# A fused recurrence and two-layer kernel: waits, banks and loads of its first piece rearranged

## The edit

- TensorE's first work waits for `pads` (four memsets, now on VectorE) instead of all constants; the other memsets and constants change places between VectorE and GpSimd, and each user waits for its own semaphore.
- In the first piece b and k are transposed into four other PSUM banks (`HH`, `OO`), and the two products into different banks; the first half of b is scaled after the first half of the reciprocal, with the second half behind it.
- In the second piece the second half of the reciprocal and `spreads(1)` come later.
- `weights_in` (seven loads on ScalarE's queue) is issued after the first evictions.
- The six block loads on ScalarE's queue get the semaphore `ti_loaded`; the first join waits for that one, the second for the other eight; those are issued in another order.

```diff
@@ -132,6 +132,7 @@
         solve = sem("solve")
         l_stored, a_loaded, w_stored, w_loaded = sem("l_stored"), sem("a_loaded"), sem("w_stored"), sem("w_loaded")
         init, zeroed, padded = sem("init"), sem("zeroed"), sem("padded")
+        pads, ti_loaded = sem("pads"), sem("ti_loaded")
         win_in, wout_in, gate_in, w_high, w_split = (sem("win_in"), sem("wout_in"), sem("gate_in"), sem("w_high"),
                                                      sem("w_split"))
         h_raw = sem("h_raw")
@@ -139,8 +140,8 @@
         h_made, hT_out, h_used = sem("h_made"), sem("hT_out"), sem("h_used")
         x2_out, x2_stored, x2_turned, x2T_out, lg_made, lg_out = (sem("x2_out"), sem("x2_stored"), sem("x2_turned"),
                                                                   sem("x2T_out"), sem("lg_made"), sem("lg_out"))
-        NINIT, NZERO = 21, 8
-        NLOAD = 14
+        NINIT, NPAD, NZERO = 22, 4, 7
+        NLOAD, NTURNED = 8, 6
         NS = NF // 2
 
         nat = lambda t: t.rearrange("b h t e -> t (b h) e")
@@ -158,6 +159,8 @@
         head = lambda ty, si, q2, o: 16 * ty + 4 * q2 + 2 * si + o
         pair = lambda ty, si, q2: 8 * ty + 2 * q2 + si
         solved = lambda ty, q2, o: 8 * ty + 4 * o + q2
+
+        product_bank = lambda p, ty: S1 if p else (S0, S1)[ty]
 
         PASSES = [(0, 0), (1, 0), (0, 1)]
 
@@ -267,9 +270,6 @@
 
         @block.sync
         def _(sp):
-            sp.wait_ge(init, NINIT)
-            sp.wait_ge(zeroed, NZERO)
-
             def to_blocks(p):
                 if p:
                     sp.wait_ge(a_loaded, 16 * p)
@@ -289,6 +289,9 @@
                 sp.wait_ge(solve, NSOLVE * (p + 1))
                 if p:
                     sp.wait_ge(w_loaded, NLOAD * 16 * p)
+                    sp.wait_ge(ti_loaded, NTURNED * 16 * p)
+                else:
+                    sp.wait_ge(init, NINIT)
                 sp.dma_start(wd_dram.rearrange("j y q s t -> (j y q) (s t)"),
                              lw[:].rearrange("p s t -> p (s t)")).then_inc(w_stored, 16)
                 sp.dma_start(td_dram.rearrange("j y q s t -> (j y q) (s t)"),
@@ -296,7 +299,7 @@
                 sp.wait_ge(w_stored, 32 * p + 32)
                 if p:
                     sp.wait_ge(ut_made, p)
-                for j in range(4):
+                for j in (1, 3, 0, 2):
                     to = (xf, wi)[j % 2]
                     for si in range(2):
                         q0 = HP * si + SUB * j
@@ -344,31 +347,25 @@
             load_w(0)
             load_b(0)
             load_r(0)
-            make(nc.gpsimd.memset(wa[0:C, :, D:HP], 1.0))
-            make(nc.gpsimd.memset(wa[C:P, :, D:HP], 0.0))
-            make(nc.gpsimd.memset(bk[:, :, D:HP], 0.0))
-            make(nc.gpsimd.memset(rv[:, :, D:HP], 0.0))
-            make(nc.gpsimd.memset(wr[:, :, 0:1], 0.0))
-            make(nc.gpsimd.memset(reset[:], 0.0))
-            make(nc.gpsimd.memset(reset[:, :, 0:1], 1.0))
+            make(nc.gpsimd.memset(mask[:], 1.0))
+            for half in halves:
+                make(nc.gpsimd.affine_select(out=mask[half], in_=mask[half], compare_op=ALU.is_gt, fill=0.0, base=0,
+                                             pattern=[[1, C]], channel_multiplier=-1))
             make(nc.gpsimd.memset(lw[:], 0.0))
-            make(nc.gpsimd.memset(mask[:], 1.0))
+            make(nc.gpsimd.affine_select(out=lw[:], in_=lw[:], compare_op=ALU.not_equal, fill=1.0, base=0,
+                                         pattern=[[-1, SUB], [1, SUB]], channel_multiplier=0))
+            make(nc.gpsimd.memset(sign[:], 1.0))
+            make(nc.gpsimd.memset(sign[0:C, 0:1], -1.0))
+            make(nc.gpsimd.memset(sign[C:P, 1:2], -1.0))
             make(nc.gpsimd.memset(mask16[:], 0.0))
             for q in range(4):
                 make(nc.gpsimd.memset(mask16[32 * q:32 * q + 32, q % 2, :], 1.0))
-            make(nc.gpsimd.memset(sign[:], 1.0))
-            make(nc.gpsimd.memset(sign[0:C, 0:1], -1.0))
-            make(nc.gpsimd.memset(sign[C:P, 1:2], -1.0))
-            make(nc.gpsimd.affine_select(out=lw[:], in_=lw[:], compare_op=ALU.not_equal, fill=1.0, base=0,
-                                         pattern=[[-1, SUB], [1, SUB]], channel_multiplier=0))
-            for half in halves:
-                make(nc.gpsimd.affine_select(out=mask[half], in_=mask[half], compare_op=ALU.is_gt, fill=0.0, base=0,
-                                             pattern=[[1, C]], channel_multiplier=-1))
             for q in range(4):
                 m16 = mask16[32 * q:32 * q + 32]
-                ins = nc.gpsimd.affine_select(out=m16, in_=m16, compare_op=ALU.is_ge, fill=0.0, base=-SUB,
-                                              pattern=[[0, 2], [0, SUB]], channel_multiplier=1)
-            make(ins)
+                make(nc.gpsimd.affine_select(out=m16, in_=m16, compare_op=ALU.is_ge, fill=0.0, base=-SUB,
+                                             pattern=[[0, 2], [0, SUB]], channel_multiplier=1))
+            for cleared in (wi, xf, ti, t32, y1):
+                make(nc.gpsimd.memset(cleared[:], 0.0))
             assert m[0] == NINIT
 
             pool.wait_ge(t1_made, 2)
@@ -377,6 +374,7 @@
             load_w(2)
             pool.wait_ge(t3_made, 2)
             pool.wait_ge(w_loaded, NLOAD * 16)
+            pool.wait_ge(ti_loaded, NTURNED * 16)
             load_b(1)
 
             for n in range(NCH - 1):
@@ -388,6 +386,7 @@
                     pool.wait_ge(y_made, n + 1)
                     nc.gpsimd.memset(bk[:, :, D:HP], 0.0).then_inc(padded, 1)
                     pool.wait_ge(w_loaded, NLOAD * 16 * (p + 1))
+                    pool.wait_ge(ti_loaded, NTURNED * 16 * (p + 1))
                     load_b(n + 2)
                 if n + 3 < NCH:
                     pool.wait_ge(t1_made, 2 * n + 6)
@@ -395,8 +394,7 @@
 
         @block.tensor
         def _(pe):
-            pe.wait_ge(init, NINIT)
-            pe.wait_ge(zeroed, NZERO)
+            pe.wait_ge(pads, NPAD)
 
             def turn(src, slot, ty, done):
                 for i in range(8):
@@ -428,24 +426,21 @@
                         pe.wait_ge(xf_out, p)
                     else:
                         pe.wait_ge(bkT_out, 2 * p + 1)
-                else:
-                    pe.wait_ge(wa_out, 2)
-                    if ty:
-                        pe.wait_ge(bkT_out, 1)
-                turn(two_of(bk), S1, ty, t3_made)
+
+                turn(two_of(bk), S1 if p else (HH, OO)[ty], ty, t3_made)
 
             def products(p, ty):
                 if ty == 0:
                     pe.wait_ge(a_out, p + 1)
-                    pe.wait_ge(bkT_out, 2 * p + 2)
-                else:
+                pe.wait_ge(bkT_out, 2 * p + (2 if p else 1 + ty))
+                if p and ty:
                     pe.wait_ge(lt_out, 2 * p + 1)
                 for si in range(2):
                     for q2 in range(4):
                         for o in range(2):
                             pr = pair(ty, si, q2)
                             q = 2 * q2 + si
-                            mm = nc.tensor.matmul(ps[:, S1 + o, q * C:q * C + C],
+                            mm = nc.tensor.matmul(ps[:, product_bank(p, ty) + o, q * C:q * C + C],
                                                   bkT[halves[o], pr, :], aT[halves[o], pr, :],
                                                   start=True, stop=True)
                 mm.then_inc(l_made, 1)
@@ -478,7 +473,7 @@
                 mm.then_inc(g_made, 1)
 
             def join_y1(p):
-                pe.wait_ge(w_loaded, NLOAD * 16 * (p + 1))
+                pe.wait_ge(ti_loaded, NTURNED * 16 * (p + 1))
                 pe.wait_ge(lt_out, 2 * p + 2)
                 pe.wait_ge(rv_out, 2 * p + 2)
                 for ty, si, q2, o in BY_SI_TY:
@@ -490,6 +485,7 @@
 
             def join_t32(p):
                 pe.wait_ge(y1_out, p + 1)
+                pe.wait_ge(w_loaded, NLOAD * 16 * (p + 1))
                 for ty, si, q2, o in BY_SI_TY:
                     at = (4 * o + q2) * SUB
                     x = solved(ty, q2, o)
@@ -534,6 +530,8 @@
                 pe.wait_ge(a_out, n + 1)
                 if n:
                     pe.wait_ge(st_out, 2 * n)
+                else:
+                    pe.wait_ge(zeroed, NZERO)
                 first = set()
                 for q2 in range(4):
                     for o in range(2):
@@ -721,9 +719,6 @@
 
         @block.scalar
         def _(act):
-            act.wait_ge(init, NINIT)
-            act.wait_ge(zeroed, NZERO)
-
             def wa_in(n):
                 for ty in range(2):
                     src = cols((S0, S1)[ty], P)
@@ -759,7 +754,7 @@
                     for ty in range(2):
                         q0 = HP * ty + SUB * j
                         to = t32[q0:q0 + SUB, :, SUB:2 * SUB] if j == 1 else ti[q0:q0 + SUB, :, SUB * j:SUB * j + SUB]
```

(34 more changed lines are left out.)

## The computation

```python
def _attn_ref(r, k, v, w, a, b):
    state = zeros((B, H, D, D))
    for t in range(S):
        y[:, :, t] = einsum('bhd,bhde->bhe', rt, state)
        Sa = einsum('bhde,bhe->bhd', state, at)
        state = state * wt[:, :, None, :] - einsum('bhd,bhe->bhde', Sa, bt) + einsum('bhd,bhe->bhde', vt, kt)
    return y

def _moe_ref(x, w_in, w_out):
    h = x @ w_in
    return maximum(0.01 * h, h) @ w_out

def _moe2_ref(x, w_gate, w1, w2):
    # the best expert e of each row: out = gate * (relu(x @ w1[e]) @ w2[e])

x = _attn_ref(...).transpose(0, 2, 1, 3).reshape(B * S, H * D)
out = _moe2_ref(_moe_ref(x, ...), ...)
```

## The kernel as it stood

| | |
|---|---|
| median of 3 runs | 1347.04 us (1343.73 to 1349.09) |
| profiled execution, its own time and its span | 1347.04 us, 1344.8 us |
| busy: TensorE, VectorE, ScalarE, GpSimd | 92%, 43%, 20%, 14% |
| mean granted clock of TensorE | 0.951 |
| issue of the load of a for the first piece | 4.62 us |
| last of the eight first load issues on GpSimd ends | 12.3 us |
| the two reductions of `spreads(1)` | at 89.22 and 90.35 us, 1.21 us each |
| the first output's scaling (`y_in(0)`) | at 118.21 us, right behind `weights_low` on VectorE |
| 66 to 80 us: TensorE busy, granted clock, DMA | 0.00 us, 0.51, 196 GB/s |
| 80 to 97 us: TensorE busy, granted clock | 15.33 us, 0.50 |
| 97 to 140 us: TensorE busy, granted clock | 39.55 us, 0.96 |
| 140 to 220 us: TensorE busy, granted clock | 79.51 us, 1.00 |

### One profiled run, no edit

The page is one execution under the profiler, slowest core; times in us unless marked ns, Lnnn a source line. Parts: engine busy times, 40 slices in busy tenths (PEclk is TensorE's granted clock), DMA queues, the critical chain, the costliest instruction groups (busy, mean ns, idle before and its releaser), DMA issues. The chain is left out here.

```text
span 1344.8 us, 39421 instructions
## 1 busy us (share of the span) xinstructions
PE 1231.4 (92%) x17878; PEld 960.6 (71%) x17878; DVE 574.5 (43%) x959; ACT 270.3 (20%) x445; POOL 183.4 (14%) x233
## 2 busy tenths in 40 slices
PE   1558999999999999999999999998659999999997
PEld 1558888888888888888888888886445566566654
DVE  4548555465546564645546555321232112121111
ACT  0104121221313131313122121211101111111111
POOL 5001111111111011111111100000011121111110
PEclk9659999999999999999999999897759999999999
DMA  5144323232313122232323221107480001100000
GB/s 78 33 110 118 46 40 56 40 56 40 56 25 62 15 53 40 49 47 42 54 40 56 40 36 30 27 3 267 131 272 20 25 26 32 33 27 30 30 21 7
DMA packets 106955, 74.41 MB, mean 55 GB/s; under 512 B 76735, under 2 KB 97218, under 8 KB 106531
## 3 DMA queue, kind: packets, MB, share of 16 engines
q0 software_dynamic: 11424, 32.62, 13.9%
q1 hardware_dynamic: 72002, 32.79, 9.3%
q10 hardware_dynamic: 23360, 6.44, 2.3%
HBM read 59.22 MB, written 13.73 MB: 54 GB/s over the span
## 5 line engine op out<-in xcount | busy, mean ns | idle before, releaser
L206 PE MATMUL cps<-wout,hT 128*128 128x320 f32 x768 | 232.1, 445 | 0.6 <-issue 0.6
L206 PEld LDWEIGHTS cps<-wout,hT 128*128 128x128 f32 x768 | 138.2, 190 | 53.3 <-issue 0.7
L257 DVE SCALAR_TENSOR_TENSOR hT<-hT 128x512 f32<-128x512 f32 x96 | 65.7, 684 | 181.8 <-ACT hT L233 181.6
L1656 PE MATMUL ey_ps<-w,ehT 128*128 x496 | 138.7, 433 | 0.4 <-DVE ehT L1731 0.4
L190 PE MATMUL cps<-xT_high,win_high 128*128 128x256 f32 x384 | 122.5, 319 | 3.0 <-PEq L1072 2.2
L1637 PE MATMUL eh_ps<-w,exT 128*128 x248 | 118.3, 600 | 2.0 <-DVE exT L1719 2.0
L1656 PEld LDWEIGHTS ey_ps<-w,ehT 128*128 128x128 f32 x496 | 91.9, 190 | 35.5 <-issue 1.1
L233 ACT COPY hT<-cps 128x512 f32<-128x512 f32 x96 | 56.2, 585 | 297.5 <-PE cps L194 287.7
L190 PE MATMUL cps<-xT_high,win_low 128*128 128x256 f32 x384 | 108.7, 283 | 0.0
L190 PE MATMUL cps<-xT_low,win_high 128*128 128x256 f32 x384 | 108.7, 283 | 0.0
L1731 DVE COPY ehT<-ehT_ps 128x512 f32<-128x512 f32 x31 | 21.5, 692 | 188.3 <-PE ehT_ps L1646 188.3
(11 more groups left out here) (217 smaller groups left out, 1949.3 us busy)
## 6 DMA issues: line engine op xcount, KB each, us to landing
w<-in_moe_w SPq DMA_DIRECT2D x8, 1280.0 KB, 14.4
w<-in_moe_w SPq DMA_DIRECT2D x8, 1024.0 KB, 11.7
wa<-in_w POOLq DMA_DIRECT2D x12, 320.0 KB, 7.9
wa<-in_a POOLq DMA_DIRECT2D x12, 320.0 KB, 8.3
bk<-in_b POOLq DMA_DIRECT2D x24, 160.0 KB, 4.6
bk<-in_k POOLq DMA_DIRECT2D x24, 160.0 KB, 5.1
rv<-in_r POOLq DMA_DIRECT2D x24, 160.0 KB, 4.7
rv<-in_v POOLq DMA_DIRECT2D x24, 160.0 KB, 5.1
```

Of the source, the lines that this page charges most:

```text
L206: mm = nc.tensor.matmul(ps[:, OO + s, 0:DM], hT[:, i % 2, h, s * P:s * P + P], wout[:, 2 * i + h, :], start=(i == 0 and h == 0), stop=(i = ...
L257: nc.vector.scalar_tensor_tensor(out=hT[:, i % 2], in0=h, scalar=SLOPE, in1=h, op0=ALU.mult, op1=ALU.max).then_inc(hT_out, 1)
L1656: mm = nc.tensor.matmul(y_ps[:, s % 2, 0:DM], hT[:, half, f, :], wt["w2"][:, bass.ds(e, 1), half * 4 + f, :], start=(half == 0 and f == 0) ...
```

## Measured

Run time went down by 1.6%.

| | before | after |
|---|---|---|
| median, us | 1345.74 (4 runs) | 1324.56 (1322.82 to 1325.0, 4 runs) |
| ratio to before, 95% interval | | 0.9838 (0.9814 to 0.9862) |
| profiled span, us | 1344.8 | 1322.9 |
| mean granted clock | 0.951 | 0.957 |
| TensorE busy, us | 1231.4 | 1231.8 |

A forecast was written before the change was run, and what follows sets the result against it. The prediction took the head as bound by one chain from engine to engine, with TensorE nearly always busy behind it. 9.7 + 7.2 + 7.0 - 2.4 = 21.5 us, from 1347.0 to 1325.5 us, range 1318 to 1333.

The forecast's parts named there:

- The start: Head: first transposes wait for four memsets and their own two loads, not all constants; 9.7 us gained.
- New PSUM banks and a halved reciprocal: First piece: banks remove a 2.12 us wait; first product and mask fall under the reciprocal's second half; 7.2 us gained.
- The blocks on their way back from DRAM: First piece, store to first join: weights loaded earlier and a start on six loads alone; 7.0 us gained.
- The loss: VectorE's busy stretch: two reductions of 1.21 us now precede the weights' low parts and first output; 2.4 us lost.
- The step that missed: TensorE's clock: idle gaps stay over 5 us, so half clock in the same stretches, no gain or loss.
- The way to the other side: TensorE stays at 1.2 GHz from 97 to 140 us: up to 38 us lost, near 1363 us; slower by over 0.5%: 0.02.

## Afterwards

### Why the prediction was right: the terms and what they measured

The kernel went from 1345.74 to 1324.56 us; 1325.5 was forecast. The main cause is a shorter chain of waits in the first piece, where no dense work fills the engines: TensorE's busy time stayed (1231.4 and 1231.8 us), and at the first state update the trace was 24.6 us ahead of the one before. This lead comes from three places: an earlier start, products that no longer wait for each other, and block loads that no longer wait for weights. The three terms and the loss came out in size, one of them with a wrong division. One step, on the clock, missed, and that the sum is right all the same is in part luck.

- **The start, forecast 9.7 us, measured 9.55.** TensorE was to start when the load of a lands, and does, at 11.47 us instead of 21.02. With the wait for all constants put back alone the kernel took 1334.0 us, 9.4 more. (The issue at 4.62 us and the 6.6 us to landing give 11.2 us and not the 11.3 of the forecast, so a gain of 9.8.) Unforeseen were 0.7 us more: ScalarE's table load ran at 2.73 us, while the engine had nothing to do, instead of at 23.09 us between the first transposes and their eviction, so the scan was 10.24 us ahead. This is read from the traces; no run tests it alone.
- **New PSUM banks and a halved reciprocal, forecast 7.2 us, measured 7.06** (from the scan to the second mask, 23.43 us before and 16.37 after). The size is right, the division is not. The forecast gave 2.1 us to the wait that the banks remove, and 5.1 to the first product and its mask, which were to fall under the second half of the reciprocal. With the whole reciprocal put back ahead of both products, the second mask came only 2.2 us later. So the larger part, 4.9 us, is left to the banks: the second product no longer waits for the first mask, which now runs beside it. No run put the old banks back.
- **The blocks on their way back from DRAM, forecast 7.0 us, measured 6.9** (from their store to the first join, 14.30 us before and 7.41 after). The 14.3 us less the 7.7 of the second piece, where no weights load, are 6.6; the other 0.4 had no row. The reason given, that 2.5 MB of weights were loading beside the blocks, and that the join may start on six of the fourteen loads, names two causes, and each alone would have been nearly enough. With the weights and the wait both put back the stretch was 14.65 us; with early weights and the common wait 8.26; with late weights and the join's own semaphore 7.2, but then the second join stood 2.5 us for the rest, and the kernel took 1328.1 us. With both put back it took 1332.0 us against 1326.2 us with the common wait alone, so the weights' traffic is the cause, and the semaphore hides most of it. That the two meet in the DMA engines is argued from their load: from 57 to 60 us they were 0.92 busy with late weights, where the first join still waited, and 0.24 with early ones, where it had begun at 57.0 us. The Trainium skill, page "DMA: Bandwidth & Descriptors", section "Queues, rings and completion order", says that a DMA engine takes turns between its queues packet by packet. The traces agree as far as they go: the six loads ahead of the weights on the same queue did not suffer, the eight on the other queue did.
- **The loss, forecast 2.4 us, measured 2.25.** The two reductions of the second piece now stand between the scores and the first output on VectorE, and the lead fell from 24.59 to 22.34 us at the first output.
- **The step that missed: "I expect half clock in the same stretches and no gain or loss from it."** The delayed output made TensorE's idle time 3.61 us instead of 1.36, its clock fell from 2.4 to 1.2 GHz, and the next 16 transposes took 3.65 us instead of 1.94. With what follows them, that cost 2.5 us: the lead fell from 22.34 us at the first output to 19.81 at the rounded input of the dense layer (`xT_high`). With the two reductions put back at their old place the transposes took 1.94 us, and these 2.5 us were won back in the trace. The kernel then took 1321.9 us, 2.7 us less, but the intervals of the two ratios overlap. The prediction did look at gaps, but only at those that were there before; it did not ask what its own loss of 2.4 us would do to the wait behind it.
- **What brought the sum back is luck.** Against the unforeseen 2.5 us stand the 0.7 us of the table load, 0.4 us more between the second mask and the state update, and 2.1 us behind the rounded input of the dense layer, none of them forecast. Of the last, 0.5 us came in the second piece, 0.6 in the fifth, 0.2 in small steps, and 0.8 behind the last output. There the granted clock was 0.77 from 905 to 935 us before, and 0.83 in the same stretch, 883 to 913 us, after, which may be a part of the 0.8. No experiment tests it, so whether it belongs to the change or to the execution stays open.
- **The way to the other side**, a whole stretch at 1.2 GHz behind the head that was to cost up to 38 us, did not come: TensorE was granted 1.00 from 76 to 95 us and from 103 to 118 us. The half clock between the two is the 2.5 us above.

### What to carry to other kernels

In a stretch where nothing fills the engines, price every wait of the chain by its row. Here the prices added up to 23.9 us, and 24.6 were measured at the end of that stretch. Work that is moved from an idle place to a busy one costs its duration and, when it lengthens a wait of TensorE, a clock fall besides: look at the wait behind the new place. When two parts of a change shorten one wait, undo them together and singly: here the single runs took 3.5 and 1.7 us more than the changed kernel, the one with both 7.4.

### What was not expected of the hardware

- The clock's rise is not bound to a step of the program. In the changed kernel it rose near 75 us, with only the reductions moved near 80.7 us, although TensorE ran the same instructions within 0.3 us of the same times from 57 to 74 us. That put the state update back by 1.9 us, against 2.9 us that the edit under test won past the first output. With late weights alone it rose only near 84 us. What moves it was not tested.
- Block loads of 16 KB (`xf`, `wi`) land 2.1 us after their issue, at the median, in the changed kernel. With 2.5 MB of weights issued on another queue meanwhile, the last of them ended a join's wait 14.65 us after the store in one kernel and 11.7 us after it in another that issued the same loads in the same order, whose first join waited for the other six loads only. What makes this difference was not tested.
- ScalarE's table load of 1.28 us left the chain when the waits at the head of its program were taken out: it starts at 23.09 us before and at 2.73 us after, though the first eviction still waits for the transposes. Why it stood behind that wait before is not shown. The Trainium skill, page "ScalarE: Activation LUTs", section "What ACT_TABLE_LOAD costs", gives about 1283 ns for the load itself, and both traces agree with 1.28 us.
